# A fused attention, MLP and top-2 expert kernel: the fourth token tile of the last MLP group held back from layer 2, and the router run on it apart

## The diff under test

In the last group the blocks 8 to 15 run layer 2 on three tiles; the split activations of the fourth tile go to a free part of xT_lo, and its 24 matmuls follow behind the logits of the other three. The router of that group runs in two batches, three tiles and then one. The group loop is written out, the high halves of expert 0's weight splits come a block earlier than the low halves, expert 1's weights are loaded when the held matmuls are done, and the first stores wait until the rows of expert 0 have landed. The router's steps themselves are the same, on a range of tiles.

```diff
+        TAIL_BANK = [6, 0, 2, 5]
+        LAST = GROUPS - 1
+        HELD = GT - 1
+        BATCH_A, BATCH_B = (LAST, slice(0, HELD), 2), (LAST, slice(HELD, GT), 3)
+        def held(t, f):
+            i = f - HALF_F
+            at = (t is gT_lo) * GROUP + i % 4 * P
+            return xT_lo[:, i // 4, at:at + P]
+        def is_held(g, f):
+            return g == LAST and f >= HALF_F
-        EXPERT0_AT = {FC1 - 5 + i: i for i in range(4)}
+        EXPERT0_HI = {FC1 - 6 + i: i for i in range(4)}
+        EXPERT0_LO = {FC1 - 5 + i: i for i in range(4)}
...
# SyncE
-            sp.wait_ge(m_l2, FC1 * GROUPS)
+            sp.wait_ge(m_held, 1)
             load_weights(1, 1)
# GpSimd
-            scatter(2)
+            scatter(*BATCH_A)
+            scatter(*BATCH_B)
...
+                if u == 0:
+                    pool.wait_ge(xg_in, 16 * UT)
                 for t in range(UT):
                     pool.wait_ge(e_y, n + 1)
# ScalarE, mlp_high (VectorE's mlp_low likewise)
+                if is_held(g, f):
+                    act.activation(gT_hi[:, b, 0:HELD * P], g_sb[:, b, 0:HELD * P], ACT.Copy)
+                    act.activation(held(gT_hi, f), g_sb[:, b, HELD * P:], ACT.Copy).then_inc(m_hi, 1)
# ScalarE, tail
+            def tail(ready):
+                tail_copy(0)
+                tail_copy(2)
+                if ready:
+                    input_hi(0, 0)
+                    input_hi(0, 1)
+                router_exp(*BATCH_A)
+                router_ln(*BATCH_A)
+                router_ex(*BATCH_A)
+                held_out()
+                tail_copy(HELD)
+                if ready:
+                    hidden_hi(0, uses[0])
+                router_exp(*BATCH_B)
+                router_ln(*BATCH_B)
+                if ready:
+                    hidden_hi(0, uses[1])
+                router_ex(*BATCH_B)
...
# VectorE, tail
+                tail_copy(1)
+                if ready:
+                    input_lo(0, 0)
+                    input_lo(0, 1)
+                router_one(*BATCH_A)
+                router_top(*BATCH_A)
+                router_weights(*BATCH_A)
+                router_slots(*BATCH_A)
+                if ready:
+                    unit_meta(0, 0, 0, 0, 32)
+                    hidden_lo(0, uses[0])
+                router_one(*BATCH_B)
+                router_top(*BATCH_B)
+                router_weights(*BATCH_B)
+                held_weights()
+                if ready:
+                    hidden_lo(0, uses[1])
+                router_slots(*BATCH_B)
...
# TensorE
-                for tt in range(GT):
+                for tt in range(HELD if is_held(g, f) else GT):
+            def layer2_held(fs):
+                for f in fs:
+                    for i, (a, w) in enumerate(((gT_hi, w_hi), (gT_hi, w_lo), (gT_lo, w_hi))):
+                        m = pe.matmul(ps[:, HELD, :], held(a, f), w[:, 1, l2_cols(f - HALF_F)],
+                                      start=False, stop=(f == FC1 - 1 and i == 2))
+            def tail(ready):
+                if ready:
+                    input_T(0, 0, 32)
+                    input_T(0, 1, 32)
+                for tt in range(HELD):
+                    router_transpose(LAST, tt, TAIL_BANK[tt])
+                for tt in range(HELD):
+                    tail_logits(tt)
+                layer2_held(range(HALF_F, FC1))
+                router_rank(*BATCH_A)
+                if ready:
+                    pe.wait_ge(e_xT_lo, 2)
+                router_transpose(LAST, HELD, TAIL_BANK[HELD])
+                if ready:
+                    pe.wait_ge(w1_ready, 2)
+                    layer1_use(0, 0, uses[0])
+                tail_logits(HELD)
+                if ready:
+                    layer1_use(0, 0, uses[1])
+                    layer1_use(0, 0, uses[2])
+                    router_rank(*BATCH_B)
+                    layer1_use(0, 0, uses[3])
...
+                layer2_tile(0, 0, 0, hidden_at)
```

More of the change, by code:

```diff
@@ L565, in _, with row_weights, scatter @@
                     split(i, k)
[L567 to L581, removed]
-                for tt in range(GT):
+            def row_weights(g, ts, r):
+                wide = [P, ts.stop - ts.start, N_EXP]
+                pool.wait_ge(r_shares, r + 1)
+                pool.tensor_tensor(rt["wf"][:, ts, :], picks[:, 0, ts, :], wa[:, ts].unsqueeze(2).to_broadcast(wide),
+                                   ALU.mult).then_inc(r_rows, 1)
+                pool.tensor_tensor(rt["eq"][:, ts, :], picks[:, 1, ts, :], wb[:, ts].unsqueeze(2).to_broadcast(wide),
+                                   ALU.mult).then_inc(r_rows, 1)
+                pool.tensor_copy(x_rows[:, :, COL_TOK:COL_TOK + 1].rearrange("p t a -> p (t a)"),
+                                 tok_id[:, GT * g:GT * (g + 1)]).then_inc(r_rows, 1)
+                pool.wait_ge(r_rows, 4 * r + 3)
+                pool.tensor_tensor(x_rows[:, ts, COL_W:COL_W + N_EXP], rt["wf"][:, ts, :], rt["eq"][:, ts, :], ALU.add).then_inc(r_rows, 1)
+                pool.wait_ge(r_rows, 4 * r + 4)
+            def scatter(g, ts, r):
+                if r < 3:
+                    row_weights(g, ts, r)
+                pool.wait_ge(r_slots, r + 1)
+                for tt in range(ts.start, ts.stop):
                     for k in range(2):
@@ L588, in _ @@
             pool.wait_ge(prefilled, 16 * N_EXP * -(-UNIT // P))
-            scatter(0)
-            scatter(1)
-            scatter(2)
+            scatter(*whole(0))
+            scatter(*whole(1))
+            scatter(*BATCH_A)
+            scatter(*BATCH_B)
             def store(u, n, s, t):
@@ L730, in rows_out, with held_out @@
                     act.wait_ge(scattered, 16 * 2 * GT * g)
-                for tt in range(2):
+                for tt in ((0, 2) if g == LAST else (0, 1)):
                     act.activation(x_rows[:, tt, 0:DM], ps[:, tt, :], ACT.Copy).then_inc(y_act, 1)
+            def held_out():
+                act.wait_ge(m_held, 1)
+                act.activation(x_rows[:, HELD, 0:DM], ps[:, HELD, :], ACT.Copy).then_inc(y_act, 1)
             def router_copy(g, tt):
@@ L762, in mlp_group @@
                         split_hi(1, HALF_AT[f], 16)
-                    if not first and f in EXPERT0_AT:
-                        with act.If(g > GROUPS - 2):
-                            split_hi(0, EXPERT0_AT[f], 32)
+                    if g == LAST and f in EXPERT0_HI:
+                        split_hi(0, EXPERT0_HI[f], 32)
                     if not first:
@@ L769, in mlp_group @@
                         if f == 6:
-                            router_exp(g - 1)
+                            router_exp(*whole(g - 1))
                         if f == 7:
-                            router_ln(g - 1)
+                            router_ln(*whole(g - 1))
                         if f == 8:
[L774 to L782, removed]
+                            router_ex(*whole(g - 1))
+            for g in range(GROUPS):
+                mlp_group(g, g == 0)
+                if g < LAST:
+                    rows_out(g, g == 0)
             def input_hi(u, t):
@@ L821, in rows_result @@
                                scale=meta_w[0:PART, s, t:t + 1]).then_inc(e_y, 1)
+            def tail(ready):
+                uses = bank_uses(0)
+                tail_copy(0)
[16 more added lines that the diff above has]
+                if ready:
+                    hidden_hi(0, uses[2])
+                    hidden_hi(0, uses[3])
+                else:
+                    input_hi(0, 0)
+                    input_hi(0, 1)
+                    for use in uses:
+                        hidden_hi(0, use)
             early = value_of_routed(act)
+            rows_out(LAST, False)
             with act.If(early > EARLY - 1):
[L825 to L829, removed]
+                tail(True)
             with act.If(early < EARLY):
[L831 to L834, removed]
+                tail(False)
             result_out(0, 0, 0)
@@ L940, in mlp_low @@
                 dve.wait_ge(m_hi, FC1 * g + f + 1)
[L941 removed]
+                if is_held(g, f):
+                    n = HELD * P
+                    dve.tensor_tensor(gT_lo[:, b, 0:n], g_sb[:, b, 0:n], gT_hi[:, b, 0:n].bitcast(F32), ALU.subtract)
+                    dve.tensor_tensor(held(gT_lo, f), g_sb[:, b, n:], held(gT_hi, f).bitcast(F32), ALU.subtract).then_inc(m_lo, 1)
+                else:
+                    dve.tensor_tensor(gT_lo[:, b, :], g_sb[:, b, :], gT_hi[:, b, :].bitcast(F32), ALU.subtract).then_inc(m_lo, 1)
             def s_copy_tail(n):
@@ L1060, in rows_out, with go, router_one, router_top @@
                     dve.wait_ge(scattered, 16 * 2 * GT * g)
-                for tt in range(2, GT):
+                for tt in ((1,) if g == LAST else (2, 3)):
                     dve.tensor_copy(x_rows[:, tt, 0:DM], ps[:, tt, :]).then_inc(y_dve, 1)
             r_step = sem("r_step")
-            R_STEPS = [0]
-            def chain(g, base, ins, k):
```

(170 more changed lines are left out.)

84 lines of the change are left out of this document (41 added, 43 removed).

## The computation

```python
# x: 1536 tokens x 512, the output of a windowed attention with sinks
h = np.maximum(x @ w_in, 0) ** 2                 # 512 -> 2048
x = h @ w_out                                    # 2048 -> 512
logits = x @ w_gate + np.log1p(np.exp(x @ w_noise)) * noise     # 8 experts
top2 = two largest logits;  w = softmax over the two
for e in range(8):                               # 512 -> 1024 -> 512
    out[tokens of e] += w * (np.maximum(x[tokens of e] @ w1[e], 0) @ w2[e])
```

## Where the time went without the edit

| | us |
|---|---|
| median of 3 runs | 728.15 (726.66 to 732.86) |
| the profiled execution's own time | 723.94 |
| its span | 722.1 |
| TensorE matmuls busy in the span | 701.0 (97%) |
| VectorE, ScalarE, GpSimd busy | 315.1, 278.1, 118.9 |
| share of TensorE in the chain that ended last | 93% |
| last layer-2 matmul of the MLP starts | 376.02 |
| TensorE's waits of the whole kernel, longest group | 5.2, for the load of expert 0's rows |

### Profiler output for the unedited kernel

The page is one execution under the profiler, slowest core; times in us unless marked ns, Lnnn a source line. Parts: engine busy times, 40 slices in busy tenths (PEclk is TensorE's granted clock), DMA queues, the critical chain, the costliest instruction groups (busy, mean ns, idle before and its releaser), DMA issues.

```text
span 722.1 us, 12496 instructions
## 1 busy us (share of the span) xinstructions
PE 701.0 (97%) x4972; PEld 622.5 (86%) x4972; DVE 315.1 (44%) x755; ACT 278.1 (39%) x550; POOL 118.9 (16%) x137
## 2 busy tenths in 40 slices
PE   8999999999999999999999799999999999999996
PEld 7878878888788887888879599999999999999984
DVE  6888744522322423124555046534435262625310
ACT  4767734422222222222441144434444443535411
POOL 4167000000000040000502202011020303011122
PEclk9999999999999999999999899999999999999999
DMA  8889309940000030004426417273563717191133
GB/s 250 257 296 302 123 4 327 388 138 1 0 1 1 0 120 0 0 0 151 185 64 262 144 37 211 99 265 65 188 142 119 211 53 256 23 312 27 23 40 46
DMA packets 40100, 92.66 MB, mean 128 GB/s; under 512 B 6762, under 2 KB 7018, under 8 KB 40042
## 3 DMA queue, kind: packets, MB, share of 16 engines
q1 hardware_dynamic: 33368, 78.21, 31.7%
q0 software_dynamic: 6528, 13.66, 9.4%
q10 hardware_dynamic: 146, 0.00, 0.0%
HBM read 67.03 MB, written 24.82 MB: 127 GB/s over the span
## 4 chain that ended last, share of the span: by engine, by line
PE 93%; ACT 2%; DVE 1%; POOL 1%; issue 1%; DMA 1%; POOLq 0%; SPq 0%; ACTq 0%; DVEq 0%
PE ps L1552 20%; PE ps L1473 17%; PE ps L1398 17%; PE ps L1584 15%; PE ps L1567 5%; PE ps L1368 4%; PE ps L1336 3%; PE ps L1349 2%; PE ps L1540 2%; PE ps L1596 1%; PE ps L1350 1%; PE ps L1380 1%; PE ps L1490 1%; PE ps L1484 1%; DMA xg<-expert_rows 1%
## 5 line engine op out<-in xcount | busy, mean ns | idle before, releaser
L1164 DVE TENSOR_TENSOR w_lo<-w_raw,w_hi 128x2048 fp32r<-128x2048 f32 x36 | 82.6, 2294 | 31.6 <-ACT w_hi L754 31.5
L596 POOL DMA_INDIRECT out<-y_sb,meta_tok x32 | 52.2, 1632 | 264.3 <-ACT y_sb L820 143.1
L1225 DVE SCALAR_TENSOR_TENSOR hT_lo<-ps,hT_hi 128x416 fp32r<-128x416 f32 (+2 forms) x64 | 37.7, 591 | 120.4 <-ACT hT_hi L794 120.0
L934 DVE SCALAR_TENSOR_TENSOR g_sb<-ps,g_sb 128x512 f32<-128x512 f32 x48 | 33.2, 692 | 120.7 <-ACT g_sb L682 120.2
L682 ACT ACTIVATE g_sb<-ps 128x512 f32<-128x512 f32 x48 | 28.8, 599 | 146.9 <-PE ps L1398 146.9
L1473 PE MATMUL ps<-w_hi,gT_hi 128*128 128x512 f32 x192 | 75.9, 395 | 2.0 <-issue 1.4
L1473 PE MATMUL ps<-w_lo,gT_hi 128*128 128x512 f32 x192 | 75.6, 394 | 0.0
L1473 PE MATMUL ps<-w_hi,gT_lo 128*128 128x512 f32 x192 | 74.7, 389 | 0.0
L1584 PE MATMUL ps<-hT_hi,w_hi 128*128 128x416 f32 x192 | 69.5, 362 | 0.0
L754 ACT ACTIVATE w_hi<-w_raw 128x2048 fp32r<-128x2048 f32 x36 | 68.9, 1915 | 0.0
L1584 PE MATMUL ps<-hT_lo,w_hi 128*128 128x416 f32 x192 | 67.5, 351 | 0.0
(11 more groups left out here) (180 smaller groups left out, 1208.7 us busy)
## 6 DMA issues: line engine op xcount, KB each, us to landing
w_raw<-w SPq DMA_DIRECT2D x32, 1024.0 KB, 9.5
v_sb<-v SPq DMA_DIRECT2D x8, 832.0 KB, 5.1
expert_rows<-pad_rows SPq DMA_DIRECT2D x24, 262.0 KB, 6.9
xg<-expert_rows SPq DMA_DIRECT2D x24, 212.9 KB
w_raw<-w_in SPq DMA_DIRECT2D x4, 1024.0 KB, 9.1
w_raw<-w_out SPq DMA_DIRECT2D x4, 1024.0 KB, 10.0
out<-pad_rows SPq DMA_DIRECT2D x16, 256.0 KB, 9.5
vt_sb<-v_tail SPq DMA_DIRECT2D x8, 480.0 KB, 7.0
```

The lines of the kernel that those rows point to most:

```text
L596: pool.indirect_dma_start(out=out, out_offset=bass.IndirectOffsetOnAxis(ap=meta_tok[0:rows, s, t:t + 1], axis=0), in_=y_sb[0:rows, n % 2, ...
L934: dve.scalar_tensor_tensor(g_sb[:, b, :], ps[:, l1_bank(f, first), :], 0.0, g_sb[:, b, :], ALU.max, ALU.mult)\
L1164: dve.tensor_tensor(piece(w_lo, s, i), piece(w_raw, s, i), piece(w_hi, s, i).bitcast(F32), ALU.subtract).then_inc(ready, 1)
L1225: dve.scalar_tensor_tensor(hT_lo[:, fs[0]:fs[-1] + 1, cols], ps[:, H_BANKS[i % 3], 0:len(fs) * n].rearrange("p (f s) -> p f s", s=n), 0.0, ...
```

## Expected

TensorE, 97% busy, was taken to bound the kernel. Removing 5.2 us of standstill and 2.2 us of low clock, against about 0.8 us of waiting and 0.8 us of new gaps, gains 5.8 us: 722.4 us, range 718.8 to 727.2.

## On the chip

Faster: a run takes 0.59% less time than it did.

The changed kernel takes 722.36 us (median of 18 runs, 720.52 to 727.87), the kernel before 726.88 us (median of 18 runs, 722.93 to 732.86). The ratio is 0.9941 with a 95% interval of 0.9918 to 0.9964: faster by 4.3 us (2.6 to 6.0).

A forecast was written before the change was run, and what follows sets the result against it.

The forecast's parts named there:

- the standstill costs more than its 5.2 us: At expert 0's last rows: TensorE stands 5.2 us, then runs 4.4 us at half clock, some 2 us more lost.
- the load goes out near 400 and lands near 404.8: Load of expert 0's last rows: issued near 400 after batch B's scatters start by 397, instead of 403.57 and answered 408.4.
- TensorE arrives near 404, about 0.8 us later: TensorE reaches expert 0's awaited rows near 404, about 0.8 us later by new short waits (first rows, held tile).
- The split moves and the later stores are off TensorE's path; the unrolled group loop is worth little: Moved weight splits and delayed first stores cost TensorE nothing; writing out the group loop gains little; no size given.
- The strongest way to a slower kernel: Batch B's chain on VectorE slips 5 us or more; standstill and low clock remain, new waits add 1.5 us: 729.7 us.

The follow-up runs named there:

- the second trace of before: The kernel before, unchanged, run and profiled once more; ratio 1.0032 (0.9999 to 1.0064) to itself.

## Afterwards

### Why the prediction was right, and where it was not

The kernel was forecast at 722.4 us, a gain of 5.8 us, within 718.8 to 727.2; it took 722.36 us and gained 4.3 (2.6 to 6.0). **The main cause of the gain** is that TensorE runs less long at the low clock. Before, it stood still for 5.2 us until the last rows of expert 0 had landed, and ran at half clock behind that; now its standstill is 1.3 to 1.5 us, and no low clock follows. From the rows' transposes to the next pass of layer 1 it takes 3.7 us instead of 5.8 and 6.4: 2.1 to 2.7 us in every pair of traces. A kernel before with four of the last eight scatters left out, and so with no such standstill, also took 3.7 us there and was 9.2 us faster (ratio 0.9873, 0.9834 to 0.9912). The rest of the gain depends on the pair of traces, measured from a mark that both kernels share (block 9 of the last MLP group): the rows are taken up 2.6 us sooner against the second trace of before, and 0.6 us later against the first. The second trace had 6.8 us at the low clock in front of the rank, which cost about 3.2 us, and the first had none. By the mean granted clock of all runs (0.989 before, 0.995 after) the time lost to the low clock fell by an estimated 4.5 us, the size of the whole gain. Whether and how the change makes the low clock in front of the rank rarer was not tried apart. (The rank are the router's two matmuls that the slots wait for; "the stretch" below goes from the mark to expert 1.)

- **That the standstill costs more than its 5.2 us** was right. It was put at 5.2 us and 2.2 us of low clock behind it, 7.4 in sum; with the four scatters left out the stretch was 7.6 us shorter, once the low clock elsewhere is taken out.
- **The step that failed is the arrival of the rows: "the load goes out near 400 and lands near 404.8".** The last scatter did start when forecast (397.2 on the clock of the kernel before, forecast 397). But the load went out at 403.7, and TensorE took the rows up at 409.0, where it had taken them up at 408.4 in the trace that the forecast was made from. The forecast took the 2.9 us from scatter to load from that trace, where the weights of expert 1 had been loaded by then. The change moves this load of 4 MB behind the held matmuls, onto the scatters; the prediction did not speak of it. Scatters landed in 7.4 us in the median instead of 2.8. With the weights loaded behind the rows it was 2.9 us again; with half of them loaded early the kernel took 718.0 us (ratio 0.9885), and TensorE had no wait for the rows at all.
- **"TensorE arrives near 404, about 0.8 us later"** was mis-sized: it ran out of work at 407.7 instead of 403.2, 4.5 us later. The new losses are a wait of 0.9 us for VectorE's split at the last block of the MLP, 1.7 us by the low clock in the held matmuls, 0.4 us for the rows of the held tile, and an idle time of 1.7 us behind the tail; against them stands a wait of 0.8 us for the last rows out, which is gone. That makes 3.9 of the 4.5 us; the rest is not accounted for. A likely reason of the first, not tried apart, is that layer 2 of the block before is three matmuls (0.7 us) shorter while both splits have an instruction more. The idle time is gone where the untaken copy of the tail is left out, and also where the weights are out of the way. With the weights behind the rows, and neither idle time nor low clock, TensorE took up the rows without a wait 66.6 us behind the mark, 0.7 us after the 65.9 at which the kernel before ran out of work: there the 0.8 us were right.
- **The standstill that is left is no measure of the gain.** Against the first trace of before it is 3.9 us shorter because TensorE comes 4.5 us later, not because the rows come sooner; against the second TensorE comes 1.2 us later and the rows 2.6 us sooner. What the shorter standstill bought in both is the clock behind it.
- **That the sum came out so near is in part luck.** It started from 728.15 us, the median of three runs; with 18 runs the kernel before takes 726.88, and the gain is 1.5 us smaller than forecast. And two errors met. Against the first trace of before, on which the forecast rests, the stretch gains only 1.5 us: 2.1 us by the clock behind the standstill, less 0.6 for the later rows. But few executions of before are as good: 5 of 25 other runs had its mean clock of 0.994 or more. The second trace, at 0.987, had the slots and rows later by over 3 us and a stretch of 104.1 instead of 100.2 us. The changed kernel had 98.7 and 98.9. The means differ by 3.4 us, inside the measured interval. What brings the low clock in front of the rank in one execution and not in the other stays open. The first 340 us also differ, by up to 5.9 us among all eight traces: three of them, all of kernels with the change, ran 3.4 to 10.2 us at the low clock near 45 us, far in front of the edited code, and the other five did not. That this is chance is likely, since two kernels with the change were without it, but it is not shown.
- **"The split moves and the later stores are off TensorE's path; the unrolled group loop is worth little"**: for the loop this was right, the last two groups up to the mark took 0.1 us less. TensorE waits for nothing among the blocks with the splits. The later stores were not tried apart.
- **The strongest way to a slower kernel**, the router steps of the held tile (batch B) slipping by 5 us, did not come: its slots were done at 395.7 on the clock of before, forecast 395.

### What to carry to other kernels

When work is moved to fill a wait, look also at what else is keyed to the point that moved: here a bulk load waited for the same matmuls and landed on the very transfers that the wait was for, and half of it did not need to. A distance from issue to landing taken from a trace holds only for the traffic of that moment. And where a trace has one long wait, anything that makes only the waiting engine slower before it is hidden; count a gain as the time at which the awaited thing arrives, and as the clock behind the wait, not as the wait that is left. Before one trace is used as the base of a sum, compare its mean granted clock with those of the other runs.

### What the hardware showed that was not expected

- In the first layer-1 passes of expert 0 of the same kernel the granted clock was 1.00 in one execution and 0.53 for 6.8 us in the other, with TensorE busy without a gap in both (63 matmuls against 36). What comes before are transposes and products of 16 columns.
- Indirect scatters of 128 rows took 2.7 to 3.0 us from issue to landing in the kernel before and 5.8 to 8.0 us beside 4 MB of weights in the changed one.
- Behind a branch over a long block that is not taken TensorE was idle for 1.7 and 1.8 us, in both traces, with no releaser. It was not idle there when the block was left out, nor when the DMA engines had less to do.
